# Attention and two gated layers on one core: a product of unit 1 in front of two transposes, and a bank changed

### Which function is being tuned?

```python
kv = np.einsum('bhsd,bhse->bhde', k, v)            # 4 batches, 8 heads, 576 tokens, 64 wide
out = np.einsum('bhsd,bhde->bhse', q, kv)
rms = np.sqrt(np.mean(out * out, axis=-1, keepdims=True) + 1e-06)
x = (out / rms * g_norm)                           # then heads beside each other: (2304, 512)
x = ((x @ moe_w_a) * (x @ moe_w_b)) @ moe_w_out    # 512 -> 1536 -> 512
gate = 1.0 / (1.0 + np.exp(-(x @ moe2_w_gate)))
y = (gate * (x @ moe2_w_val)) @ moe2_w_out
```

### Which lines change?

In TensorE's order the first product of unit 1, `product(0, 1, 0)`, stands between the transposes of step 4 and those of step 5; before, it stood behind those of step 6. The transposes of step 5 (`LATE - 2`) write bank 4 and no longer bank 3, into which that product opens. Their wait becomes that for the queries of step 5 to have been copied out of bank 4; the product's becomes that for the queries of step 6 to have been copied out of bank 3, where it was the copy of step 5's transposes. ScalarE's and VectorE's orders are as they were, but for the bank that `write_x(5)` reads.

```diff
         def xT_place(s):
-            return 3 if s == LATE - 2 else 7
+            return 4 if s == LATE - 2 else 7
...
                 before = before_in_bank(xT_place, s)
                 if before >= 0:
                     pe.wait_ge(x_ready, before + 1)
-                if xT_place(s) == qT_place(LATE - 1):
-                    pe.wait_ge(qT_ready, LATE)
+                if s == LATE - 2:
+                    pe.wait_ge(qT_ready, s + 1)
...
                     if u == 1:
 
-                        pe.wait_ge(x_ready, LATE - 1)
+                        pe.wait_ge(qT_ready, LATE)
...
             transpose_x(3)
             product(0, 0, 0)
             transpose_x(4)
+            product(0, 1, 0)
             transpose_x(5)
             transpose_x(6)
-            product(0, 1, 0)
             keys_times_values(2, 0)
             product(0, 0, 3)
```

### What does the profiler show before the change?

One profiled execution on the slowest core, in us unless ns is written; L12 is line 12 of the kernel. 1 busy time (PEld: TensorE's weight loads), 2 busy tenths in 40 slices (PEclk: granted clock), 3 DMA queues, 4 the chain that ended last, 5 costly groups with the idle time before them and its releaser, 6 DMA issues.

```text
span 868.7 us, 17128 instructions
## 1 busy us (share of the span) xinstructions
PE 854.3 (98%) x6167; PEld 836.7 (96%) x6167; DVE 666.6 (77%) x1302; ACT 526.3 (61%) x1067; POOL 19.0 (2%) x69
## 2 busy tenths in 40 slices
PE   7999999999999999999999999999999999999998
PEld 4789999999999999999999999999999999999998
DVE  4888888855887895999986989895667885676673
ACT  5867775444666565767575565574656574656453
POOL 1111110000000000000000000000000000000000
PEclk9999999999999999999999999999999999999999
DMA  9882268894778881898982445785345685446186
GB/s 348 249 301 100 98 206 328 306 315 154 248 261 293 292 287 50 294 353 299 328 277 97 145 164 191 225 290 145 127 156 208 201 298 156 146 146 231 64 242 192
DMA packets 96520, 191.44 MB, mean 220 GB/s; under 512 B 6836, under 2 KB 47028, under 8 KB 96436
## 3 DMA queue, kind: packets, MB, share of 16 engines
q1 hardware_dynamic: 96356, 190.28, 65.0%
q10 hardware_dynamic: 80, 0.07, 0.0%
HBM read 147.85 MB, written 42.47 MB: 219 GB/s over the span
## 4 chain that ended last, share of the span: by engine, by line
PE 92%; DMA 3%; DVE 2%; issue 1%; SPq 1%; ACT 1%; POOL 0%; POOLq 0%; DVEq 0%; ACTq 0%
PE psum L1059 57%; PE psum L1149 16%; PE psum L1147 10%; PE psum L1095 5%; DMA wo<-wo_dram 2%; DMA q_in<-in_q_dram 1%; DMA wo_dram<-wo 1%; PE psum L921 1%; PE psum L981 1%; PE psum L941 1%; PE psum L999 1%; PE psum L965 1%; SPq L640 0%; DVE w_lo L1703 0%; DVE t_raw L1732 0%
## 5 line engine op out<-in xcount | busy, mean ns | idle before, releaser
L1059 PE MATMUL psum<-x_hi,w_hi 128*128 128x384 f32 x1008 | 341.4, 339 | 0.7 <-DVE h L1643 0.4
L1059 PE MATMUL psum<-x_hi,w_lo 128*128 128x384 f32 x1008 | 337.8, 335 | 0.0
L1059 PE MATMUL psum<-x_lo,w_hi 128*128 128x384 f32 x1008 | 337.3, 335 | 0.0
L1059 PEld LDWEIGHTS psum<-x_hi,w_hi 128*128 128x128 f32 x1008 | 189.2, 188 | 4.7 <-issue 1.8
L1059 PEld LDWEIGHTS psum<-x_lo,w_hi 128*128 128x128 f32 x1008 | 189.4, 188 | 0.0
L1059 PEld LDWEIGHTS psum<-x_hi,w_lo 128*128 128x128 f32 x1008 | 189.2, 188 | 0.0
L1404 ACT ACTIVATE h_parts<-h 128x384 fp32r<-128x384 f32 x188 | 96.8, 522 | 78.7 <-PE psum L1149 37.4
L1703 DVE TENSOR_TENSOR w_lo<-s_raw,w_hi 128x512 fp32r<-128x512 f32 x144 | 98.8, 687 | 52.4 <-ACT w_hi L1299 52.3
L1149 PE MATMUL psum<-wo,h_parts 128*128 128x256 f32 x1134 | 136.5, 283 | 0.0
L1149 PEld LDWEIGHTS psum<-wo,h_parts 128*128 128x128 f32 x1134 | 136.4, 192 | 0.1
L1703 DVE TENSOR_TENSOR w_lo<-w_raw,w_hi 128x512 fp32r<-128x512 f32 (+1 forms) x144 | 79.4, 552 | 65.6 <-ACT w_hi L1299 65.6
(11 more groups left out here) (107 smaller groups left out, 797.6 us busy)
## 6 DMA issues: line engine op xcount, KB each, us to landing
wo<-wo_sums_dram SPq DMA_DIRECT2D x60, 512.0 KB, 4.5
wo<-wo_dram SPq DMA_DIRECT2D x57, 512.0 KB, 5.4
s_raw<-s_dram SPq DMA_DIRECT2D x48, 512.0 KB, 4.8
s_dram<-s_raw SPq DMA_DIRECT2D x24, 512.0 KB, 4.0
wo_dram<-wo SPq DMA_DIRECT2D x24, 512.0 KB, 7.1
w_raw<-in_moe_w_a_dram SPq DMA_DIRECT2D x18, 512.0 KB, 3.8
w_raw<-in_moe_w_b_dram SPq DMA_DIRECT2D x18, 512.0 KB, 4.6
wo_sums_dram<-wo SPq DMA_DIRECT2D x9, 1024.0 KB, 8.3
```

The lines of the kernel that those rows point to most:

```text
L1059: last = pe.matmul(to[:, 0:HT], w[:, u % 2, at, c, :], xx[:, i, c, :], start=(OPENS[i] and c == 0 and n_pass == 0), stop=(c == 1 and n_pas ...
```

### What were the times without the change?

| what | before |
|---|---|
| time, median of 3 runs | 871.14 us (870.53 to 871.55) |
| the profiled execution: its own time | 870.52 us |
| the profiled execution: span of the records | 868.7 us |
| TensorE matmul busy | 854.3 us (98%) |
| VectorE busy | 666.6 us (77%) |
| ScalarE busy | 526.3 us (61%) |
| chain of work that ended last: share of TensorE | 92% |
| the same chain: DMA, VectorE, ScalarE | 3%, 2%, 1% |

### What was expected?

TensorE, busy for 98% of the span, was taken to bound the kernel; the key-value product starting 0.5 us earlier gave 871.14 - 0.5 = 870.65 us, with a range of 869.7 to 871.6 us.

### Faster or slower?

Run time stayed within half a per cent, up by 0.26%.

The changed kernel takes 873.14 us (median of 22 runs, 871.24 to 876.57) where the kernel before takes 870.91 us (22 runs, 869.75 to 874.72). The ratio is 1.0026 with a 95% interval of 1.0015 to 1.0037: slower by 2.2 us, with an interval of 1.3 to 3.2 us.

The account below looks back on a forecast made before the run.

Parts of the forecast that it names:

- The idle time and what it gives back: Before step 5's transposes: the product fills 1.02 us of TensorE idle; ScalarE's copy of step 6 limits the gain to 0.5 us.
- What follows is bound by TensorE, and I expect the 0.5 us to last: After the key-value product's start, 34.12 in place of 34.60: the 0.5 us gain lasts to the end, 0.06% of the time.
- The 0.38 us stall: Inside the second key-value product: may grow and take back the 0.5 us, if what feeds it comes at a fixed time.
- way to a slower end: Moved instructions meet a longer stall of issue, 1.9 us as at one key-value product: 872.55 us; slower by over 0.2%: 0.07.

### Why was the prediction wrong?

**The main cause.** The change is slower because the moved product is also a signal. SyncE holds back a batch of DMAs until two products are done; with the second product moved ahead, the batch goes out at 32.12 us instead of 34.70. A 16 KB block, by its size and place one of TensorE's instructions, whose transfer started at 35.45 us, just ahead of that batch's first data, now starts at 37.96 us, in the midst of the batch's transfers, and TensorE stands still for 2.68 us instead of 0.38 us. Shown from both sides: the old order with the batch released at 32.15 us stalls for 2.30 us and takes 874.27 us against 871.84 us; the new order with the batch released by the third product stalls for 0.17 us and takes 870.66 us. Some executions lose more behind the stall: in the profiled one of the old order with the early batch, TensorE was granted half its clock for 3.4 us right after it, which made 2.1 us of lag into 3.6.

**The idle time and what it gives back: right.** The prediction put the product into 1.02 us of idle time ahead of step 5's transposes, and said that not 1.2 us but only 0.5 us would be saved, since the key-value product behind it waits for ScalarE's copy of step 6. The trace shows that: the idle time is gone, and a wait of 0.87 us for that copy has come. The gain was 0.39 us. The rest is the hand-over: the copy ends at 34.28 us (33.59 + 0.69) and the key-value product starts at 34.42, 0.14 us that the sum had left out.

**"What follows is bound by TensorE, and I expect the 0.5 us to last": this step failed.** The forecast was 870.65 us, 0.5 us faster than before. It treated TensorE's own waits as all that a moved instruction can change. The term that was missing is 2.68 - 0.38 = 2.30 us of stall. With the gain, 2.30 - 0.39 = 1.9 us slower, inside the 1.3 to 3.2 us that was measured. That the batch would leave earlier could be read beforehand: the gate stands in SyncE's program, and the trace of the kernel before shows the batch leaving at 34.70 us, on the heels of the product, and the instruction packet at 35.45 us, at the head of it. How long the batch would hold the packet up could not.

**The 0.38 us stall: seen, but not what feeds it.** The prediction knew of a stall of 0.38 us inside the second key-value product and said that it may grow and take back the 0.5 us "if what feeds it comes at a fixed time". What feeds it didn't come at a fixed time; it came 2.5 us later, because the change itself moved what stands ahead of it. The prediction's way to a slower end, with 7% for a loss of over 0.2%, was that the moved instructions meet a longer stall of issue, and it named 1.9 us and 872.55 us. The kind of stall was right, the cause wasn't in it, and the size is luck: the 1.9 us stood ahead of another key-value product, which waited for its keys and values. Their last load landed at 13.77 us, TensorE went on at 13.86 us, and the next instruction packet started only at 13.92 us.

**The bank: left out without a word, and no cost of it is seen.** With the bank and the waits changed alone the kernel takes 871.58 us against 871.84 us, a ratio of 0.9995 (0.998 to 1.001).

Left open: which of the DMAs in the batch holds the block up was not tried, nor was what share of the 2.2 us is lost clock. That the moved product, freed of this, is worth its 0.39 us in time is seen in the trace only; the run with the later batch gives 0.9986, and its interval (0.997 to 1.0002) doesn't exclude no gain at all.

### What carries over to other kernels?

Before an instruction is moved, list everyone who waits for its semaphore, the DMA queue too: a product that ends earlier also starts the transfers that were gated on it. Where the trace shows even a short stall of issue, first see whether it stands at a wait for a load, as the 1.9 us did here; if the program has no wait there, look up when an instruction block is fetched and what bulk transfers start just ahead of it. If a gate only paces transfers, tie it to a later event once its old one has moved: here that was one number, and it took the loss away.

### What did the runs show of the hardware?

A 16 KB packet of the instruction queue shares the DMA engines with the data, and a batch that is issued before it can hold it up for longer than TensorE's lead. In six traces TensorE goes on 1.3 to 1.6 us after its end, so it is taken for a block of TensorE's instructions. The packet starts 0.85 to 0.96 us after the first key-value product of batch 2 does when the batch comes behind it, and 2.4 to 3.5 us after it when the batch comes ahead. It does not wait for the whole batch: at most 1.56 of the batch's 2.23 MB had moved when it started in the changed kernel. The edge is sharp: the batch issued 0.10 us after that start goes with a stall of 0.38 us, and one issued 0.12 us before it with 1.56 us (one trace each, of two orders of TensorE).

The Trainium skill, "Runtime: NRT & Kernel Launch", section on instruction fetch mechanics, says that instructions come in blocks of 16 KiB over a DMA queue of the sequencer's own, while the current block runs, and that the cost of a block's edge is mostly hidden. The trace agrees on the 16 KB packets (50 in the span); the cost isn't hidden here, with 2.68 us at one edge.

The Trainium skill, "DMA: Bandwidth & Descriptors", section on queues, rings and completion order, says that each DMA engine takes turns between the queues that have work, a whole packet of typically some 9 to 17 descriptors at a time. The trace shows the block starting some 2.6 us later than with the engines free (3.54 - 0.96), with the data queue's packets at 104% of the engines in between: 589 of the profile's packets in 2.5 us, some 37 for each of 16 engines. Whether the profile counts packets as that section does, and when the fetch was asked for, is not in the records, so how many turns it waited for, and where, stays open.
